# Block copies of the split inputs, the rest rows and the convolution's place in a two-layer MLP kernel

## What was changed

The split input becomes one tile `in_split` with hi and lo side by side, and the rest rows are held on both halves: `x_raw_rest` is loaded twice, `conv_rest`, `y_rest` have 128 rows, and ScalarE swaps the halves of `rest_both` in two copies where it copied one half. `move_halves` has two DMAs of 256 KB in place of six of 128 KB. The taps of a tile are spread over the A phase and the following B phase, seven in each, and the inputs are split at the end of group 1, not 2, in the main loop and the phase behind it.

```diff
@@ -66,13 +66,12 @@
         tap_inv = sb("tap_inv", [P, 2])
         tap_w = sb("tap_w", [P, 2, TAPS])
         x_raw = sb("x_raw", [P, width])
-        x_raw_rest = sb("x_raw_rest", [REST, width])
+        x_raw_rest = sb("x_raw_rest", [P, width])
         conv = sb("conv", [P, TILE])
-        conv_rest = sb("conv_rest", [REST, TILE])
-
-
-        in_hi = [sb(f"in_hi{i}", [P, BLOCKS, TILE], F32R) for i in range(2)]
-        in_lo = [sb(f"in_lo{i}", [P, BLOCKS, TILE], F32R) for i in range(2)]
+        conv_rest = sb("conv_rest", [P, TILE])
+
+
+        in_split = [sb(f"in_split{i}", [P, 2, BLOCKS, TILE], F32R) for i in range(2)]
 
         act = sb("act", [P, GROUP, TILE])
         g = sb("g", [P, GROUP, TILE])
@@ -140,7 +139,8 @@
         def _(sp):
             def load_x(tile):
                 sp.dma_start(x_raw[:, :], x[tile, 0:P, :]).then_inc(x_loaded, 16)
-                sp.dma_start(x_raw_rest[:, :], x[tile, P:D, :]).then_inc(x_loaded, 16)
+                for rows in HALVES:
+                    sp.dma_start(x_raw_rest[rows, :], x[tile, P:D, :]).then_inc(x_loaded, 16)
 
             def load_quarter(q):
                 s, m = q % 2, q // QUARTERS
@@ -154,17 +154,15 @@
             def move_halves(m, tile, last=False):
 
                 i, before = source(m, tile, last)
-                for part, ready in ((in_hi[i], in_hi_ready[i]), (in_lo[i], in_lo_ready[i])):
-                    sp.wait_ge(ready, 2 * before + 2)
-                    lower, upper = (part[rows, :, :].bitcast(F32) for rows in HALVES)
-                    sp.dma_start(lower[:, 2, :], upper[:, 0, :]).then_inc(in_moved[i], 16)
-                    sp.dma_start(upper[:, 2, :], lower[:, 0, :]).then_inc(in_moved[i], 16)
-                    sp.dma_start(upper[:, 1, :], lower[:, 1, :]).then_inc(in_moved[i], 16)
+                sp.wait_ge(in_lo_ready[i], 2 * before + 2)
+                lower, upper = (in_split[i][rows, :, :, :].bitcast(F32) for rows in HALVES)
+                sp.dma_start(lower[:, :, 2, :], upper[:, :, 0, :]).then_inc(in_moved[i], 16)
+                sp.dma_start(upper[:, :, 2, :], lower[:, :, 0, :]).then_inc(in_moved[i], 16)
 
             def store_out(tile):
                 sp.wait_ge(y_ready[B], 2 * tile + 2)
                 sp.dma_start(out[tile, 0:P, :], y[B][:, :]).then_inc(out_stored, 16)
-                sp.dma_start(out[tile, P:D, :], y_rest[B][:, :]).then_inc(out_stored, 16)
+                sp.dma_start(out[tile, P:D, :], y_rest[B][0:REST, :]).then_inc(out_stored, 16)
 
 
             sp.sem_inc(out_stored, 32)
@@ -214,17 +212,17 @@
                 if first:
                     pe.wait_ge(w_lo_ready, 3 * k + 1)
                 if k == 0:
-                    pe.wait_ge(in_moved[i], 96 * before + 96)
+                    pe.wait_ge(in_moved[i], 32 * before + 32)
                 for c in range(k * GROUP, (k + 1) * GROUP, 2):
                     h, f = up_pair(m, c)
                     if not first_phase(n, 0):
                         pe.wait_ge(act_ready, n - GROUP + 2 + c % GROUP)
                     for b in range(BLOCKS):
-                        for part, (w, v) in enumerate(((win_lo, in_hi), (win_hi, in_hi), (win_hi, in_lo))):
+                        for part, (w, lo) in enumerate(((win_lo, 0), (win_hi, 0), (win_hi, 1))):
                             begin, end = b == 0 and part == 0, b == BLOCKS - 1 and part == 2
-                            nc.tensor.matmul(h[0], w[m][HALVES[0], b, f], v[i][HALVES[0], b, :],
+                            nc.tensor.matmul(h[0], w[m][HALVES[0], b, f], in_split[i][HALVES[0], lo, b, :],
                                              start=begin, stop=end)
-                            up = nc.tensor.matmul(h[1], w[m][HALVES[1], b, f], v[i][HALVES[1], b, :],
+                            up = nc.tensor.matmul(h[1], w[m][HALVES[1], b, f], in_split[i][HALVES[1], lo, b, :],
                                                   start=begin, stop=end)
                     up.then_inc(h_ready, 2)
 
@@ -319,10 +317,10 @@
                     sc.wait_ge(conv_step[0], TAPS * tile + TAPS)
                 else:
                     sc.wait_ge(y_ready[A], 2 * tile + 2)
-                nc.scalar.activation(in_hi[i][:, 0, :], main[:, :], ACT.Copy).then_inc(in_hi_ready[i], 1)
+                nc.scalar.activation(in_split[i][:, 0, 0, :], main[:, :], ACT.Copy).then_inc(in_hi_ready[i], 1)
                 if m == A:
                     sc.wait_ge(conv_step[1], TAPS * tile + TAPS)
-                nc.scalar.activation(in_hi[i][0:REST, 1, :], rest[:, :], ACT.Copy).then_inc(in_hi_ready[i], 1)
+                nc.scalar.activation(in_split[i][:, 0, 1, :], rest[:, :], ACT.Copy).then_inc(in_hi_ready[i], 1)
 
             def leave_psum(phase_no):
 
@@ -330,12 +328,14 @@
                 nc.scalar.copy(y_upper[:, :], y_ps[0][:, :]).then_inc(upper_copied, 1)
                 nc.scalar.copy(rest_upper[:, :], y_rest_ps[0][:, :]).then_inc(upper_copied, 1)
 
-            def lower_rest(phase_no, before):
+            def swap_rest(phase_no, before):
 
                 sc.wait_ge(y_emptied, 2 * phase_no + 2)
                 if before:
                     sc.wait_ge(*before)
-                nc.scalar.copy(rest_low[:, :], rest_both[REST:P, :]).then_inc(rest_low_ready, 1)
+                lower, upper = HALVES
+                nc.scalar.copy(rest_swapped[lower, :], rest_both[upper, :]).then_inc(rest_swapped_ready, 1)
+                nc.scalar.copy(rest_swapped[upper, :], rest_both[lower, :]).then_inc(rest_swapped_ready, 1)
 
             def phase(m, phase_no, side):
 
@@ -362,25 +362,25 @@
             split_hi(A, 0)
             phase(A, 0, {0: [lambda: split_weights_hi(2)], 1: [lambda: split_weights_hi(3)],
                          2: [lambda: split_weights_hi(4), lambda: split_weights_hi(5), lambda: split_hi(A, 1)]})
-            phase(A, 1, {0: [lambda: leave_psum(0), lambda: lower_rest(0, None)],
+            phase(A, 1, {0: [lambda: leave_psum(0), lambda: swap_rest(0, None)],
                          1: [lambda: split_weights_hi(6), lambda: split_weights_hi(7)],
                          2: [lambda: split_hi(B, 0, CHUNKS)]})
             with sc.Fori(0, tiles - 2) as t:
                 p0 = 2 * t + 2
                 phase(B, p0, {0: [lambda: leave_psum(p0 - 1),
-                                  lambda: lower_rest(p0 - 1, (y_ready[A], 2 * t + 2))],
-                              2: [lambda: split_hi(A, t + 2, CHUNKS * p0)]})
+                                  lambda: swap_rest(p0 - 1, (y_ready[A], 2 * t + 2))],
+                              1: [lambda: split_hi(A, t + 2, CHUNKS * p0)]})
                 phase(A, p0 + 1, {0: [lambda: leave_psum(p0),
-                                      lambda: lower_rest(p0, (y_ready[A], 2 * t + 4))],
-                                  2: [lambda: split_hi(B, t + 1, CHUNKS * (p0 + 1))]})
+                                      lambda: swap_rest(p0, (y_ready[A], 2 * t + 4))],
+                                  1: [lambda: split_hi(B, t + 1, CHUNKS * (p0 + 1))]})
             p0 = 2 * tiles - 2
             phase(B, p0, {0: [lambda: leave_psum(p0 - 1),
-                              lambda: lower_rest(p0 - 1, (y_ready[B], 2 * (tiles - 2)))],
-                          2: [lambda: split_hi(B, tiles - 1, CHUNKS * p0, last=True)]})
+                              lambda: swap_rest(p0 - 1, (y_ready[B], 2 * (tiles - 2)))],
+                          1: [lambda: split_hi(B, tiles - 1, CHUNKS * p0, last=True)]})
             phase(B, p0 + 1, {0: [lambda: leave_psum(p0),
-                                  lambda: lower_rest(p0, (y_ready[A], 2 * tiles))]})
+                                  lambda: swap_rest(p0, (y_ready[A], 2 * tiles))]})
             leave_psum(p0 + 1)
-            lower_rest(p0 + 1, (y_ready[B], 2 * (tiles - 1)))
+            swap_rest(p0 + 1, (y_ready[B], 2 * (tiles - 1)))
 
 
         @block.gpsimd
@@ -429,17 +429,17 @@
 
             def conv_tap(part, k, tile):
 
-                raw, acc, rows = ((x_raw, conv, P), (x_raw_rest, conv_rest, REST))[part]
+                raw, acc = ((x_raw, conv), (x_raw_rest, conv_rest))[part]
                 if (part, k) == TAP_ORDER[0]:
-                    ve.wait_ge(x_loaded, 32 * tile + 32)
+                    ve.wait_ge(x_loaded, 48 * tile + 48)
                     if not (isinstance(tile, int) and tile == 0):
                         ve.wait_ge(*split_of(A, tile - 1))
                 if k == 0:
-                    nc.vector.tensor_scalar(acc[:, :], raw[:, 0:TILE], tap_w[0:rows, part, 0:1], None,
+                    nc.vector.tensor_scalar(acc[:, :], raw[:, 0:TILE], tap_w[:, part, 0:1], None,
                                             ALU.mult).then_inc(conv_step[part], 1)
                 else:
                     ve.wait_ge(conv_step[part], TAPS * tile + k)
-                    nc.vector.scalar_tensor_tensor(acc[:, :], raw[:, k:k + TILE], tap_w[0:rows, part, k:k + 1],
```

(47 more changed lines are left out.)

## What the kernel has to compute

```python
# x: (4, 4096, 192); weight: (8, 7); w_in: 192 x 2048; w_out: 2048 x 192
w = exp(weight - max(weight, axis=-1)); w = w / (sum(w, axis=-1) + 1e-09)
out = np.einsum('hk,bskhg->bshg', w, x_unf)     # x_unf: 7 shifted rows, zeros ahead

h = x @ w_in;  r = np.maximum(h, 0.0);  g = r * r;  x = g @ w_out      # layer A
h = x @ w_in;  g = np.maximum(0.01 * h, h);         out = g @ w_out    # layer B
```

## Where the time went without the edit

| | before |
|---|---|
| median of 3 runs | 2313.85 us |
| the profiled execution, its own time | 2310.71 us |
| span of its profile | 2308.8 us |
| PE (TensorE matmul) busy | 2228.2 us, 97% |
| PEld (weight load, overlaps PE) busy | 1987.8 us, 86% |
| DVE (VectorE) busy | 1786.6 us, 77% |
| ACT (ScalarE) busy | 1318.7 us, 57% |
| mean granted TensorE clock | 0.995 |
| copies in_hi, in_lo | 192 + 192 issues of 128 KB, 2.4 us to landing (median) |

### Its profile

How to read it: one execution, slowest core, us unless ns; L and a number is a source line. 1 busy time by engine, 2 the same in 40 slices (tenths; PEclk the granted TensorE clock), 3 DMA queues, 4 the chain that set the end, 5 groups by cost and what they waited for, 6 DMA issues and landing times.

```text
span 2308.8 us, 52246 instructions
## 1 busy us (share of the span) xinstructions
PE 2228.2 (97%) x19496; PEld 1987.8 (86%) x19496; DVE 1786.6 (77%) x2825; ACT 1318.7 (57%) x2387; POOL 41.6 (2%) x28
## 2 busy tenths in 40 slices
PE   6899999999999999999999999999999999999998
PEld 4798888888888998898888998898888989889987
DVE  7787777878777878777787778787778777787865
ACT  3655555555555555555555556555555556555554
POOL 3300000000000000000000000000000000000000
PEclk8999999999999999999999999999999999999999
DMA  3211101111011111011010111110111101111101
GB/s 97 76 30 38 36 20 41 41 27 34 21 40 41 27 35 40 20 41 41 27 34 20 41 41 27 34 41 21 41 41 27 34 20 41 41 27 34 33 22 29
DMA packets 47527, 82.29 MB, mean 36 GB/s; under 512 B 8592, under 2 KB 8592, under 8 KB 47504
## 3 DMA queue, kind: packets, MB, share of 16 engines
q1 hardware_dynamic: 47360, 81.97, 13.7%
q10 hardware_dynamic: 144, 0.01, 0.0%
HBM read 19.03 MB, written 12.58 MB: 14 GB/s over the span
## 4 chain that ended last, share of the span: by engine, by line
PE 53%; DVE 24%; issue 9%; SPq 5%; ACT 5%; DMA 4%; DVEq 1%; ACTq 0%
PE h_ps L225 20%; DVE g_lo L470 7%; PE h_ps L227 6%; DVE conv_rest L442 5%; PE y_ps L253 5%; PE y_rest_ps L244 5%; PE y_rest_ps L250 5%; PE y_ps L242 5%; PE y_ps L247 5%; DVE g L465 5%; DVE conv L442 4%; DMA in_lo<-in_lo 3%; ACT g_hi L310 2%; ACT act L302 2%; SPq L161 2%
## 5 line engine op out<-in xcount | busy, mean ns | idle before, releaser
L310 ACT ACTIVATE g_hi<-g 128x512 fp32r<-128x512 f32 x1024 | 645.3, 630 | 475.9 <-DVE g L465 346.9
L302 ACT ACTIVATE act<-h_ps 128x512 f32<-128x512 f32 x1024 | 576.8, 589 | 385.9 <-PE h_ps L227 380.7
L470 DVE TENSOR_TENSOR g_lo<-g,g_hi 128x512 fp32r<-128x512 f32 x1024 | 708.0, 691 | 47.6 <-ACT g_hi L310 15.8
L225 PE MATMUL h_ps<-in_hi,win_lo 64*128 64x512 f32 x1536 | 598.9, 390 | 64.5 <-DMA in_lo<-in_lo 60.8
L227 PE MATMUL h_ps<-in_hi,win_lo 64*128 64x512 f32 x1536 | 599.3, 390 | 0.0
L227 PE MATMUL h_ps<-in_hi,win_hi 64*128 64x512 f32 x1536 | 595.3, 388 | 0.0
L225 PE MATMUL h_ps<-in_hi,win_hi 64*128 64x512 f32 x1536 | 595.2, 387 | 0.0
L225 PE MATMUL h_ps<-in_lo,win_hi 64*128 64x512 f32 x1536 | 595.0, 387 | 0.0
L227 PE MATMUL h_ps<-in_lo,win_hi 64*128 64x512 f32 x1536 | 595.0, 387 | 0.0
L463 DVE TENSOR_TENSOR g<-act 128x512 f32<-128x512 f32 x512 | 347.0, 698 | 252.1 <-ACT act L302 252.1
L465 DVE SCALAR_TENSOR_TENSOR g<-act 128x512 f32<-128x512 f32 x512 | 339.1, 682 | 121.2 <-ACT act L302 121.2
(11 more groups left out here) (44 smaller groups left out, 1859.3 us busy)
## 6 DMA issues: line engine op xcount, KB each, us to landing
in_hi<-in_hi SPq DMA_DIRECT2D x192, 128.0 KB, 2.4
in_lo<-in_lo SPq DMA_DIRECT2D x192, 128.0 KB, 2.4
x_raw<-x_tiles SPq DMA_DIRECT2D x32, 259.0 KB, 2.8
out_tiles<-y SPq DMA_DIRECT2D x32, 256.0 KB, 2.0
x_raw_rest<-x_tiles SPq DMA_DIRECT2D x32, 129.5 KB, 3.3
out_tiles<-y_rest SPq DMA_DIRECT2D x32, 128.0 KB, 2.3
stage_in<-w_in_a SPq DMA_DIRECT2D x4, 384.0 KB, 4.6
stage_out<-w_out_a SPq DMA_DIRECT2D x4, 384.0 KB, 5.4
```

The lines of the kernel that those rows point to most:

```text
L225: nc.tensor.matmul(h[0], w[m][HALVES[0], b, f], v[i][HALVES[0], b, :], start=begin, stop=end)
L302: nc.scalar.activation(act[:, c % GROUP, :], h_ps[c % GROUP][:, :], ACT.Relu if m == A else ACT.Copy).then_inc(act_ready, 1)
L310: nc.scalar.activation(g_hi[:, c % G_RING, :], g[:, c % GROUP, :], ACT.Copy).then_inc(g_hi_ready, 1)
L470: nc.vector.tensor_tensor(g_lo[:, c % G_RING, :], g[:, c % GROUP, :], g_hi[:, c % G_RING, :].bitcast(F32), ALU.subtract).then_inc(g_lo_rea ...
```

## Forecast, written ahead of the run

TensorE was taken to bound the kernel, idling about 1.4 us per tile on block copies. From 2313.85 us, 42.8 us in the loop and about 2.4 us at the start, with 0.6 us for the tail, gave 2269 us, range 2261 to 2283.

## Timing with the edit

The edit saved 2.1% of the run time.

| | before | after |
|---|---|---|
| median | 2313.01 us (4 runs, 2309.62 to 2315.19) | 2263.11 us (4 runs, 2261.74 to 2263.91) |
| ratio, 95% interval | | 0.9785 (0.9773 to 0.9798) |
| profiled execution: its time, span | 2310.71, 2308.8 us | 2263.76, 2262.0 us |
| PE busy | 2228.2 us | 2220.3 us |
| DVE busy, ACT busy | 1786.6, 1318.7 us | 1784.5, 1370.1 us |

The changed kernel is 2.15% faster: 49.9 us by the medians, 46.8 us by the two profiled spans.

The account below looks back on a forecast made before the run.

Parts of the forecast that it names:

- Either alone covers the 1.4 us: A-input copies: split one group earlier (about 8.8 us) or four of six issues fewer (about 2.4 us) each removes the per-tile wait.
- off the path: Second half-height copy on ScalarE, once per phase: about 0.6 us, claimed not to delay the kernel.
- The rival: B phase's first two groups: VectorE lateness holds TensorE 2 us or more a tile; about 2330 us; slower given 0.03.
- The sum: Whole kernel: 2313.85 us less the loop's 42.8, about 2.4 back at the start, tail 0.6; 2269 us.
- The loop: Steady loop: TensorE's idle before block copies, 42.8 us, about 1.4 us once per tile, goes away.
- The start: First 110 us: most of 18.0 us of waits stays, four issues fewer give back about 2.4 us.
- The tail: End of the kernel: "the tail gains 0.6 us".

## Looking back

### Why the prediction was right, and what in it was not

**What bounded the kernel and what would go: right.** The forecast was that TensorE idles about 1.4 us once per tile until block copies land, that the change takes this wait away, and that no new one comes in the loop. 32 waits on the copies became 2, and the time went from 2313.0 to 2263.1 us, inside the range of 2261 to 2283 us. The steps by which the wait was to go (the input split one group earlier, and four copy issues fewer) did not give the gain, neither of them alone; the spreading of the taps, which the forecast had only as what makes room for the earlier split, gave it. So the time came out right in part by luck.

**The main cause of the gain is the spreading of the convolution over both phases.** With it alone, six copies and the split left where they were, the kernel took 2260.7 us, ratio 0.9780 (0.9764 to 0.9796), as much as the whole change (2263.1 us). VectorE had 14 taps in the B phase and worked back to back there; with seven of them in the A phase it ended the input's split 7.6 us instead of 3.7 us ahead of TensorE's need, and the x load that waits for the last tap was issued 5.9 us ahead of the copies instead of right in front of them. The chain of copies then fits.

**"Either alone covers the 1.4 us", of the earlier split and of four issues fewer: wrong on the second and wrong in effect on the first.** With the copies changed alone the kernel took 2329.9 us, 0.7% slower than before, and TensorE's wait grew from 1.43 to 1.71 us. I counted 2.4 us saved by four issues. So much they save, but measured from the first x load's issue to the last landing 0.28 us was left: the larger copies took 1.46 us longer to land, and the second load of the rest rows stands ahead of them and took 0.64 us. The split moved alone, with all 14 taps packed in front of it, did end the wait on the copies, but put two waits of about 0.5 us per tile in its place: 2291.8 us. Added to the spread taps the earlier split brought nothing to be measured (2260.2 against 2260.7 us).

**The second copy on ScalarE "off the path": true only with the taps spread.** It makes VectorE wait 0.64 us longer per phase. Where VectorE is back to back, this delays the split by as much (with the copies changed alone, 0.70 us against TensorE's need); where it has slack, nothing is seen of it.

**The rival, that VectorE's lateness would hold TensorE at the activated chunks: real, but not here.** It was priced at 16.8 us of VectorE's work in the 17.3 us of the B phase's first two groups and left unlikely; in the changed kernel TensorE has no such wait. With all 14 taps instead of seven in those two groups, in the kernel with the earlier split alone, it came, at 1 us per tile, half of it at the PSUM sums that VectorE has to empty.

**The sum: two terms were mis-sized and partly cancelled.** The loop was put at -42.8 us, the idle time as the profile counts it; it gave -52.1 us. A wait also costs what the idle column doesn't hold: 0.16 us, since a matmul's counted busy time reaches past the moment at which the next could have started, and 0.10 us until the next pair is at full pace; 0.26 us by 30 waits is 7.8 us. The start was put at -2.4 us and measured +4.2 us. By the kernel with the taps spread, the earlier split and the old six copies, whose start is 1.5 us longer than before, 2.7 us of this are the new copies: the x load in three parts, and copies that land later (4.25 us for the first where it was 2.76 us). Of the other 1.5 us, 1.0 us is the first B phase's wait for its copies (2.5 us instead of 1.5 us, in both kernels): taps of the next tile now stand ahead of that split. The tail was put at +0.6 us (only so does the sum come to 2269 us, though the text has it as a gain) and took +1.1 us. -52.1 + 4.2 + 1.1 = -46.8 us, against the -44.6 us that the three terms had summed to; the medians moved by 49.9 us, as the profiled execution of before was near the fast end of its runs and that of after near the slow end.

**What the change could have left out.** The new copies and the rest rows on both halves cost about 3 us of the gain: with both other parts and the old six copies the kernel took 2260.2 us, against 2263.1 us. The two spans differ by 3.8 us, all of it in the start and the tail. The spread taps alone would have done.

### What to carry to other kernels

When a wait ends on a DMA, follow the chain ahead of it: here it led to a vector engine that was back to back in every second phase, and moving half of its extra work to the other phase was worth the 50 us that fewer DMAs were not. Fewer issues pay only if the larger transfer doesn't land later by as much, and work that is added for them has to be set against the busiest phase, not the mean busy share (VectorE stood at 77%). Price a stall of the matmul engine by the start times of the matmuls on both sides of it; with the earlier split alone, 60 stalls of a quarter of a microsecond cost 31 us where the idle column showed 14.6 us.

### What the runs showed of the hardware

TensorE's clock fell to half behind some short waits. In the kernel with the copies alone, the wait of 1.84 us that ended at 1144.23 us was followed by some 3 us in which matmul pairs started every 0.42 us instead of every 0.23 us. The table of stretches (us, PE busy and instructions, PEld, DVE, ACT, POOL, granted clock, DMA share, GB/s):

```profile
1141.00:1144.00 3.00, 1.39 (x14) 0.92 (x10) 2.90 (x6) 2.14 (x4) 0.00 (x0) 1.00 0.65 173
1145.00:1148.00 3.00, 3.00 (x18) 2.40 (x16) 0.00 (x0) 0.00 (x0) 0.00 (x0) 0.50 0.00 0
1149.00:1152.00 3.00, 3.00 (x30) 2.63 (x28) 2.82 (x5) 2.57 (x6) 0.00 (x0) 1.00 0.00 0
```

A granted clock of 0.50 is the level of 1.2 GHz, 1.00 that of 2.4 GHz. In that kernel it fell behind four of 30 waits (about 717, 1144, 1643 and 2070 us), at some 1.6 us each; in the kernel before, with waits of at most 1.7 us, behind none. So waits that grow by a third of a microsecond can cost several times that in some of their instances. The length alone doesn't decide it: the four waits were of 1.8 to 1.9 us. The clock stayed at 1.00 behind five others in that kernel of 1.85 to 2.0 us, and behind the one of 2.5 us in front of the changed kernel's first B phase. The Trainium skill, page TensorE: Matmul & The Clock Gate, Part 1, says that "the default state is throttled, and activity releases the throttle"; the two levels and the recovery under load agree with this trace.

The 256 KB copies between the partition halves were slow to land for their size. 256 KB on 64 partitions took 3.6 us (median), 128 KB on 64 partitions 2.4 us, while 259 KB from HBM to 128 partitions took 2.8 us and 256 KB from 128 partitions to HBM 2.0 us. The two larger ones were issued 0.7 us apart and the six smaller ones about 0.6 us apart, so that several were in flight together, and this doesn't tell the number of partitions from the company. The Trainium skill, page DMA: Bandwidth & Descriptors, section Anatomy of one DMA, fits a DMA of the GpSimd path by a fixed 2.0 us plus its bytes over 436 GB/s. These copies are issued by SyncE, for which the fit isn't made. By it an estimate is 2.3 us for 128 KB, which is near the 2.4 us here, and 2.6 us for 256 KB, which is near the x load's 2.8 us but neither the store's 2.0 us nor the copies' 3.6 us; the measurement decides.
